# Where two small pieces of work stand in the order of TensorE and VectorE, in a kernel of attention, mixer and routed experts

### Which function is being tuned?

```python
logits = np.einsum('bsd,de->bse', x, w_gate)
local_gate = 1.0 / (1.0 + np.exp(-np.einsum('bsd,de->bse', x, w_local).squeeze(-1)))
...
        fresh_e = int(np.argmax(logits[b, s]))
        if s == 0 or local_gate[b, s] < 0.5:
            e = fresh_e
        else:
            e = prev_e if prev_e >= 0 else fresh_e
        prev_e = e
...
        h = np.maximum(x[b, s] @ w1[e], 0.0)
        out[b, s] = p[e] * (h @ w2[e])
```

### What was edited?

Three lines move. In TensorE's order of tile 1, the second half of `up(1, 1, 1, ...)` (six products) now stands before `late_picks`. In VectorE's order of tile 1, `keep_h(1, 0)` now stands before `late_index`. In VectorE's order of a tile in the loop, the sixth weight unit, `unit(DC + 1)`, now stands before `keep_h(g, 0)`.

```diff
@@ experts_pe
             up(1, 1, 0, range(DC), own)
             up(1, 1, 1, range(DC // 2), none)
             turn_h(1, 0)
+            up(1, 1, 1, range(DC // 2, DC), none)
             late_picks(pe)
-            up(1, 1, 1, range(DC // 2, DC), none)
             down(1, 1, range(1), own)
             turn_h(1, 1)
@@ experts_dve
             scale_y(1)
             router.tables()
+            keep_h(1, 0)
             router.late_index()
-            keep_h(1, 0)
             keep_h(1, 1)
             keep_x_lo(dve, 2)
@@ experts_dve, tile
                 scale_y(g)
                 unit(DC)
+                unit(DC + 1)
                 keep_h(g, 0)
-                unit(DC + 1)
                 keep_x_lo(dve, g + 1)
                 keep_h(g, 1)
                 unit(DC + 2)
```

### What did one profiled run look like?

How to read it: one execution, slowest core, us unless ns; L and a number is a source line. 1 busy time by engine, 2 the same in 40 slices (tenths; PEclk the granted TensorE clock), 3 DMA queues, 4 the chain that set the end, 5 groups by cost and what they waited for, 6 DMA issues and landing times.

```text
span 607.0 us, 9641 instructions
## 1 busy us (share of the span) xinstructions
PE 587.2 (97%) x3282; PEld 517.3 (85%) x3283; DVE 279.3 (46%) x623; ACT 242.8 (40%) x423; POOL 125.5 (21%) x160
## 2 busy tenths in 40 slices
PE   4899999999999999999999999999999999999994
PEld 3899898898889998899998988987888888888883
DVE  6466466634412122211222346648426947594711
ACT  5898786333211111111110323242127834783521
POOL 2999992000000000000000000010221312131221
PEclk9899999999999999999999999998999999999998
DMA  8495731532001000000005242245114958395010
GB/s 313 187 353 215 294 145 38 173 137 73 0 1 52 1 1 0 28 26 0 1 1 191 70 154 89 81 176 212 36 55 164 320 189 309 127 346 207 31 41 33
DMA packets 25178, 73.87 MB, mean 122 GB/s; under 512 B 2815, under 2 KB 4367, under 8 KB 25136
## 3 DMA queue, kind: packets, MB, share of 16 engines
q1 hardware_dynamic: 22128, 65.37, 30.0%
q0 software_dynamic: 2592, 7.62, 3.7%
q10 hardware_dynamic: 416, 0.33, 0.2%
HBM read 67.02 MB, written 7.08 MB: 122 GB/s over the span
## 4 chain that ended last, share of the span: by engine, by line
PE 93%; DMA 3%; DVE 1%; issue 1%; SPq 1%; ACT 1%; POOL 0%; DVEq 0%; POOLq 0%; ACTq 0%
PE bank L506 70%; PE bank L1562 4%; PE bank L1574 3%; PE bank L1596 3%; PE bank L1595 3%; PE bank L1195 2%; DMA q_raw<-in_qT_dram 2%; PE bank L550 2%; PE bank L573 2%; PE bank L1162 1%; PE bank L587 1%; DMA xs<-mixed,take 1%; PE bank L562 1%; PE bank L1593 0%; PE bank L902 0%
## 5 line engine op out<-in xcount | busy, mean ns | idle before, releaser
L506 PE MATMUL bank<-uT,wbuf 128*128 128x384 f32 x768 | 147.5, 340 | 0.0
L506 PE MATMUL bank<-wbuf,hid 128*128 128x512 f32 x576 | 145.4, 397 | 0.4 <-DVE hid L803 0.4
L506 PEld LDWEIGHTS bank<-uT,wbuf 128*128 128x128 f32 x768 | 136.2, 188 | 7.8 <-issue 3.3
L506 PEld LDWEIGHTS bank<-wbuf,hid 128*128 128x128 f32 x576 | 105.6, 188 | 21.2 <-issue 0.7
L759 ACT ACTIVATE hid<-bank 128x384 fp32r<-128x384 f32 x64 | 31.5, 492 | 223.0 <-PE bank L506 223.0
L803 DVE SCALAR_TENSOR_TENSOR hid<-bank,hid 128x384 fp32r<-128x384 f32 x64 | 35.7, 558 | 175.0 <-ACT hid L759 175.0
L506 PE MATMUL bank<-wbuf,hT 128*128 128x512 f32 x360 | 90.4, 399 | 0.0
L506 PE MATMUL bank<-wbuf,xT 128*128 128x512 f32 x360 | 90.1, 399 | 0.0
L506 PEld LDWEIGHTS bank<-wbuf,xT 128*128 128x128 f32 x360 | 67.1, 190 | 13.3
L506 PEld LDWEIGHTS bank<-wbuf,hT 128*128 128x128 f32 x360 | 65.2, 188 | 12.5 <-issue 0.3
L1767 DVE CUSTOM_DVE_ANT_0 TS<-bank,bias 128x256 f32<-128x256 f32 (+1 forms) x96 | 34.6, 399 | 32.8 <-PE bank L1562 32.7
(11 more groups left out here) (227 smaller groups left out, 625.3 us busy)
## 6 DMA issues: line engine op xcount, KB each, us to landing
raw<-in_w_dram SPq DMA_DIRECT2D x32, 512.0 KB, 5.0
late_raw<-in_w_dram SPq DMA_DIRECT2D x32, 512.0 KB, 5.2
raw<-in_w_ch_dram SPq DMA_DIRECT2D x16, 512.0 KB, 3.2
k_raw<-in_kT_dram SPq DMA_DIRECT2D x7, 960.0 KB, 4.9
vs<-in_vw_dram SPq DMA_DIRECT2D x8, 715.0 KB, 8.2
q_raw<-in_qT_dram SPq DMA_DIRECT2D x7, 768.0 KB, 7.1
mixed<-x SPq DMA_DIRECT2D x12, 256.0 KB, 2.2
q_raw<-in_qT_dram SPq DMA_DIRECT2D x3, 256.0 KB, 4.6
```

The lines of the kernel that those rows point to most:

```text
L506: last = pe.matmul(dst, lhs[a], rhs[b_], start=start and i == 0, stop=stop and i == 2)
```

### What were the times without the change?

| what | value |
|---|---|
| median of 3 runs | 607.6 us (606.72 to 608.99) |
| the profiled execution's own time | 608.99 us |
| span of the profile | 607.0 us |
| TensorE matmul busy | 587.2 us (97%) |
| VectorE busy | 279.3 us (46%) |
| ScalarE busy | 242.8 us (40%) |
| GpSimd busy | 125.5 us (21%) |
| granted TensorE clock over the span | 0.99 |

### What was expected?

The prediction took TensorE to bound the kernel where both edits act. It summed 607.6 + 1.24 (router) + 2.84 (expert loop) = 611.7 us, lowered to 611.4 for engines catching up, range 609.6 to 612.8.

### What happened to the run time?

Run time went up by 0.51%.

The changed kernel takes 610.84 us (median of 5 runs, 609.7 to 611.19) beside 607.6 us before (median of 5 runs, 606.72 to 608.99). The ratio is 1.0051, with a 95% interval of 1.0033 to 1.0070: slower by 3.2 us, inside the forecast range.

The account below looks back on a forecast made before the run.

Parts of the forecast that it names:

- Step 1: Where both edits act: TensorE holds 93% of the chain, so the change can only remove or add a TensorE wait.
- Step 2: Expert tiles splitting weights: VectorE's extra 1.21 us split fits where it idled 1.04 us; without idle time, hT comes later.
- Step 3: Expert loop: TensorE stalls for late hT, 0.10 us hand-over included, by 0.87, 0.16, 0.53, 0.87 and 0.41 us, sum 2.84.
- Step 4: Router, tile 1: six products ahead of late_picks delay index, gather and turn of xs, costing 1.24 us.
- Step 5: Expert loop: stalls return on VectorE, whose later work follows TensorE, so they add up: 607.6 + 1.24 + 2.84 = 611.7 us.
- The rival: Expert loop: VectorE and ScalarE run ahead during stalls, first delays remove later ones; about 608.8 us, no separate chance given.
- The 0.3 us taken off the sum for engines that catch up: Whole kernel: engines that catch up may regain a little, so 611.7 us became 611.4.
- slower: Whole kernel: outcome class of the forecast, given chance 0.72.
- within half a per cent: Whole kernel: outcome class of the forecast, time within half a per cent, given chance 0.24.

### Why was the prediction right, with two terms that were off?

**The main cause.** One line makes the kernel slower: VectorE's sixth weight split, put ahead of the low part of hT (the turned hidden half, which TensorE's product with w2, `down`, reads). With this line alone the kernel took 611.29 us against 607.23 (ratio 1.0066, interval 1.0049 to 1.0083); with the router's two lines alone it took 607.19 against 607.23 (ratio 0.9994, interval 0.9980 to 1.0009). In the trace of the changed kernel the line shows as stalls of TensorE, between the turn of xs (the next tile's gathered rows) and the first chunk of down, of 1.01, 0.28, 0.68, 1.01 and 0.54 us in five of the six tiles that split weights, 3.52 us in all. TensorE had no idle time there before, so nothing absorbs them: from the turn of xs in tile 2 to the last products the changed kernel takes 161.1 us, the kernel before 157.5, 3.6 us more. With a third split ahead of hT the stalls were 10.19 us and the time 619.79 us, of which about 3 us came from a lower granted clock behind two of the stalls.

**Step 1: TensorE bounds the stretch, so an edit can only remove or add a wait of it.** Right. TensorE's busy time is 587.0 us after and 587.2 before; the loss is idle time.

**Step 2: a split is paid where VectorE has no idle time before hT.** Right, tile by tile. In the tile where VectorE used to wait 1.04 us for ScalarE's part of hT, the split fits in and costs nothing (distance 0.35 us before and after). In the tile where VectorE had just ended a split when hT was due, hT's low part starts 1.02 us later against the turn of xs, and TensorE with it.

**Step 3: the size of the stalls, 0.87 + 0.16 + 0.53 + 0.87 + 0.41 = 2.84 us.** Too small by 0.12 to 0.15 us in each, 3.52 measured. The mis-sized term is the hand-over from the end of hT to TensorE's product, put at 0.10 us. That is what tile 1 shows, outside the loop, where the waits are on constants (hT ended at 432.09 us in the kernel before, and the product began at 432.19). In the loop it is 0.25 us (481.29 to 481.54 in the changed kernel). The trace before didn't settle it: in the second tile that splits weights, hT ended at 482.19 us and the product began at 482.44, but the product came 0.36 us behind the turn of xs there, as in every tile, so the gap could be slack as well as hand-over. The forecast took 0.15 us of it for slack. In the loop the wait for the weight units, with its register work, stands between the wait for hT and the product. With that wait put ahead of the wait for hT, the hand-over fell to 0.14 us and the stalls to 3.11 us; whether the register work or the wait itself took the time is open. The Trainium skill, Perfetto Trace Analysis, section "Summary: the profiler window per engine type", says that what the profiler shows of a VectorE instruction leaves out the propagation of its semaphore; the 0.10 to 0.14 us that remain between two busy spans agree with it.

**Step 4: the router's edit (six products moved ahead of the one that selects the later tiles' rows) costs these six products, 1.24 us.** Wrong in size: the step let the whole delay of the gather's issue reach the turn of xs, as if the transfer took the same time wherever it starts. The gather was issued 1.39 us later in the changed kernel (6.10 us after TensorE's turn of hs, the first hidden half of tile 1, instead of 4.71), somewhat more than 1.24, since the six products hold TensorE for 427.26 - 425.79 = 1.47 us from their start to the next product. But the turn of xs moved only 0.3 to 0.6 us: it came 9.37, 9.65, 9.58 and 9.45 us after the turn of hs in the four traces with both router lines, and 9.08 and 9.24 us in the two with the old order. On average that is 9.51 against 9.16, 0.35 us. The rest came back in the transfer. With the old order the gather took 4.37 and 4.54 us from issue to the turn, with the new one 3.27, 3.55, 3.49 and 3.35. In these two traces of the old order one 16 KB packet of instructions starts within 0.06 us of the gather's own packets (1.7 us after the issue) and takes 1.1 to 1.3 us; the gather's last packets end 3.8 and 4.0 us after the issue. In the other four that packet falls 0.5 to 0.8 us before the issue or 2.9 us after it, and the gather's packets end after 2.9 to 3.2 us. With VectorE's router line alone the packet met the gather again, and it took 4.29 us. With TensorE's router line alone the packet overlapped the first 0.5 us of the gather's packets only, and the gather landed after 3.9 us. So eight traces agree on contention with the fetch, but no run moved the fetch by itself: this cause is supported, not shown. The Trainium skill, DMA: Bandwidth & Descriptors, section "Issuing engines are not separate DMA queues", says that transfers issued by different engines run on the same 16 DMA engines and interleave; that a fetch of instructions runs among their packets is what these traces show.

**Step 5: the stalls add up and are not regained.** Right. The rival, that VectorE and ScalarE run ahead of a stalled TensorE and end near 608.8 us, fails: the fifth such tile, which directly follows the fourth, stalls 1.01 us, as much as the second. With a third split ahead of hT, two tiles were expected to get back 0.7 to 0.8 us each (stalls of 1.4 and 1.3 us, against 2.1 with a third split paid in full), and stalled 2.13 and 2.06 us. VectorE then waited 0.26 and 0.6 us for ScalarE's casts of the weights, and these follow ScalarE's part of hT, which follows TensorE.

The two errors have opposite signs: 0.7 us too little for the stalls, 0.9 us too much for the router. The forecast's own terms summed to 4.1 us and the trace's to 3.9 (3.52 + 0.35). So it is in part luck that 611.4 us was forecast and 610.84 measured: either error alone would have put the sum 0.7 or 0.9 us from the trace's. The 0.3 us taken off the sum for engines that catch up has no support, since no tile regained anything. The measured 0.51% also lies on the border between the forecast's "slower" (0.72) and "within half a per cent" (0.24), and its interval, 0.33 to 0.70%, spans both.

One number of the profiles misleads here: the spans differ by 1.8 us, the medians by 3.2. In the trace before, the granted clock is 0.66 from 410 to 415 us, in the last products of the mixer, and it is 1.00 there in the changed kernel's. The same stretch shows 0.83 with the loop's line alone and 1.00 with the third split, on code that none of the edits touches, so it is no effect of the change. Of the eight traces four show such a fall; their turn of hs comes at 425.75 to 428.35 us, and at 424.62 to 425.43 in the other four.

### What carries over to other kernels?

Before putting optional work ahead of an operation that the bounding engine waits for, read the idle time of the engine that does it just before that operation, tile by tile: with 1.04 us idle a 1.13 us split cost nothing here, with none it cost 1.01 us, and an average over the loop would have hidden both. A gap between producer and consumer is not slack until the hand-over is known, so look for a place of the same code where the consumer is seen waiting, and where there is none, give the hand-over a range. Put waits that need register work ahead of the wait that ends last: here it took 0.11 us off the hand-over. Moving a request later need not move its result as much: look at what else is on the DMA engines at both moments.

### What did the runs show of the hardware that was not expected?

- TensorE's granted clock can fall at a wait between dense products, but the length of the wait alone doesn't tell when. With a third split ahead of hT, a wait of 1.89 us, with TensorE busy 2.11 of 4 us, was followed by a granted clock of 0.57 over the next 4 us (from the 2.4 GHz level to the 1.2 GHz level for most of it), and 21 products took 6.53 us instead of 5.05. A wait of 1.82 us was followed by 0.67 over 4 us. In the same run waits of 0.81, 1.20, 1.46 and 1.58 us left the clock at 1.00. Yet with the router's TensorE line alone, it was 0.50 behind a wait of 1.34 us, which followed 24 small products (128x46). In the changed kernel, waits of at most 0.77 us in the loop left it at 1.00. The Trainium skill, TensorE: Matmul & The Clock Gate, section "HAM oscillation — how this bites in real kernels", tells of the same loss in a kernel whose groups of products are 3 to 5 us of waiting for DMA apart; here shorter waits were enough. Each of the two falls with the third split cost 1.6 us more than the wait itself.
- A fetch of instructions (one packet of 16 KB, 0.9 to 1.3 us) runs among the DMA packets of the data. A gather of 256 KB that started together with it took 4.3 to 4.5 us to be used, and 3.3 to 3.6 us where the two didn't meet. That the fetch is the cause is supported by eight traces and not shown.
